# Retention ahead of two mixtures of experts, one core: weights in quarters, one per chunk; q scaled last; constants in two loads; five products of zeros at the start

### What is the reference?

```python
# retention, B=4 batches, H=8 heads, S=768 steps, D=64
gamma = 1.0 - 2.0 ** (-5.0 - np.arange(H))
for t in range(S):
    state = gamma * state + outer(k[:, :, t], v[:, :, t])
    y[:, :, t] = 1 / sqrt(D) * (q[:, :, t] @ state)
x = y as (3072, 512)
# soft mixture, 8 experts, 4 slots each, w1 (8, 512, 1024), w2 (8, 1024, 512)
logits = x @ phi                      # phi (512, 32)
slot_input = softmax(logits, tokens).T @ x
slot_out[e] = relu(slot_input[e] @ w1[e]) @ w2[e]
x = softmax(logits, slots) @ slot_out
# routed mixture: each token to the nearest of 8 experts, two layers of the same sizes
```

### What was edited?

Five edits, all in the first stage.

1. Weights of slots 0 to 4 come as quarters of 512 KB, one behind each chunk from n = 2 to n = 21. The wait for such a slot is for all four (`in_slot`).
2. In the queue of loads q and k of chunk n+1 now stand ahead of v of chunk n. SyncE's loop over batches is unrolled.
3. `scale_q` of chunk n+2 is VectorE's last step of chunk n, where it was its second.
4. The constants come in two loads: ident, causal, qf and kf (352 columns, 176 KB) first; the rest (431.5 KB) behind q and k of chunk 0. The two bf16 copies are made behind chunk 23's logits.
5. TensorE multiplies zeros five times (128x128 by 128x256) after VectorE's first memset and before it waits for the constants. The results are overwritten.

```diff
-for _name, _n in (("ident", P), ("causal", P), ("strict", P), ("ones", P), ("rep", P), ("qf", CH * H),
-                  ("kf", CH * H), ("own", E * SL), ...
+for _name, _n in (("ident", P), ("causal", P), ("qf", CH * H), ("kf", CH * H), ("strict", P), ("ones", P),
+                  ("rep", P), ("own", E * SL), ...
+EARLY = _C["strict"][0]
+FIRST = 5
+QUARTERS = 4
...
         @block.sync
-            sp.dma_start(cst[:, :], consts).then_inc(consts_in, 16)
+            sp.dma_start(cst[:, 0:EARLY], consts[:, 0:EARLY]).then_inc(consts_in, 16)
...
-            def load_batch(b, between={}):
-                for c in range(CH):
-                    n1 = CH * b + (c + 1)
-                    for t, src, used, arrived in ((0, q, qs_ready, q_in), (1, k, ks_ready, k_in), (2, v, y_ready, v_in)):
-                        sp.wait_ge(used, n1)
-                        sp.dma_start(qkv[c % 3][t].rearrange("p (h d) -> p h d", h=H),
-                                     src[ds(b, 1), :, c * P:(c + 1) * P, :].rearrange("o h p d -> (o p) h d")
-                                     ).then_inc(arrived[c % 3], 16)
-                    if c in between:
-                        load, e = between[c]
-                        load(e)
+            def load_chunk(n, t, src, used, arrived):
+                b, c = n // CH, n % CH
+                sp.wait_ge(used, n + 1)
+                sp.dma_start(qkv[c % 3][t].rearrange("p (h d) -> p h d", h=H),
+                             src[b:b + 1, :, c * P:(c + 1) * P, :].rearrange("o h p d -> (o p) h d")
+                             ).then_inc(arrived[c % 3], 16)
+
+            def quarter_w1(e, slot, at):
+                sp.dma_start(W[:, slot * SLOT + at * F:slot * SLOT + (at + 1) * F], w1[e, at * P:(at + 1) * P, :]
+                             ).then_inc(w_in[slot], 16)
+
+            def quarter_w2(e, slot, at):
+                per = KF // QUARTERS
+                sp.dma_start(W[:, slot * SLOT:(slot + 1) * SLOT].rearrange("p (k d) -> p k d", k=KF)[:, at * per:(at + 1) * per, :],
+                             w2[e].rearrange("(k p) d -> p k d", p=P)[:, at * per:(at + 1) * per, :]).then_inc(w_in[slot], 16)
...
-            load_batch(0, {3: (first_w1, 0)})
-            with sp.Fori(1, B - 1) as b:
-                load_batch(b)
-            load_batch(B - 1, {0: (first_w2, 0), 3: (first_w1, 1)})
-
-            first_w2(1)
-            first_w1(2)
+            load_chunk(0, 0, q, qs_ready, q_in)
+            load_chunk(0, 1, k, ks_ready, k_in)
+            sp.dma_start(cst[:, EARLY:CONSTS], consts[:, EARLY:CONSTS]).then_inc(all_consts_in, 16)
+            for n in range(NT):
+                if n + 1 < NT:
+                    load_chunk(n + 1, 0, q, qs_ready, q_in)
+                    load_chunk(n + 1, 1, k, ks_ready, k_in)
+                load_chunk(n, 2, v, y_ready, v_in)
+                if 2 <= n < FIRST * QUARTERS + 2:
+                    slot, piece = (n - 2) // QUARTERS, (n - 2) % QUARTERS
+                    if slot % 2:
+                        quarter_w2(slot // 2, slot, piece)
+                    else:
+                        quarter_w1(slot // 2, slot, piece)
             sp.wait_ge(logits_ready, NT)
...
         @block.vector
-            V.memset(acc[:, :], 0.0)
+            V.memset(acc[:, :], 0.0).then_inc(zeros_ready, 1)
...
-            V.tensor_copy(strictb[:, :], const("strict"))
-            V.tensor_copy(onesb[:, :], const("ones"))
...
-                if not last:
-                    dve.wait_ge(qkT_ready, n + 2)
-                    scale_q(b, c + 2)
                 if not first:
                     copy_logits(n - 1)
                 if c % CH < CH - 1:
...
                         V.tensor_copy(R[1], up).then_inc(state_ready, 1)
+                if not last:
+                    dve.wait_ge(qkT_ready, n + 2)
+                    scale_q(b, c + 2)
...
             copy_logits(NT - 1)
+            dve.wait_ge(all_consts_in, 16)
+            V.tensor_copy(strictb[:, :], const("strict"))
+            V.tensor_copy(onesb[:, :], const("ones"))
...
         @block.tensor
+            pe.wait_ge(zeros_ready, 1)
+            for _ in range(5):
+                mm(psA[:, 0:DM // 2], acc[:, 0:P], acc[:, 0:DM // 2], start=True, stop=True)
             pe.wait_ge(consts_in, 16)
...
             chunk(0, 0, first=True)
             pe.wait_ge(z_out[0], 16)
             pe.wait_ge(phis_in, 48)
+            pe.wait_ge(all_consts_in, 16)
...
+            def in_slot(slot, g):
+                return 16 * (g + (QUARTERS if slot < FIRST else 1))
...
-                pe.wait_ge(w_in[2 * u], 16 * (g + 1))
+                pe.wait_ge(w_in[2 * u], in_slot(2 * u, g))
...
-                    pe.wait_ge(w_in[2 * u + 1], 16 * (g + 1))
+                    pe.wait_ge(w_in[2 * u + 1], in_slot(2 * u + 1, g))
```

More of the change, by code:

```diff
@@ L34 @@
 _at = 0
-for _name, _n in (("ident", P), ("causal", P), ("strict", P), ("ones", P), ("rep", P), ("qf", CH * H),
-                  ("kf", CH * H), ("own", E * SL), ("et", E), ("it", TT), ("tile_no", NT),
+for _name, _n in (("ident", P), ("causal", P), ("qf", CH * H), ("kf", CH * H), ("strict", P), ("ones", P),
+                  ("rep", P), ("own", E * SL), ("et", E), ("it", TT), ("tile_no", NT),
                   ("places", 3 * E), ("lane", P), ("own_lane", 1)):
@@ L181, in retention_two_mixtures @@
         am2 = am.rearrange("p (r j) t -> p r j t", r=2)
-        consts_in = sem("consts_in")
+        consts_in, all_consts_in, zeros_ready = sem("consts_in"), sem("all_consts_in"), sem("zeros_ready")
         small_in = sem("small_in")
@@ L1431, in constants @@
     put("causal", p[:, None] <= p[None, :])
-    put("strict", p[:, None] < p[None, :])
-    put("ones", 1.0)
-    put("rep", p[:, None] % SL == p[None, :] % SL)
     gamma = 1.0 - 2.0 ** (-5.0 - np.arange(H, dtype=np.float64))
@@ L1438, in constants @@
     put("kf", (gamma[None, None, :] ** -s).reshape(P, CH * H))
+    put("strict", p[:, None] < p[None, :])
+    put("ones", 1.0)
+    put("rep", p[:, None] % SL == p[None, :] % SL)
     put("own", np.broadcast_to((np.arange(SL)[None, :] // SPE == np.arange(E)[:, None]).reshape(1, E * SL), (P, E * SL)))
```

### Where does the old version spend its time?

The page is one execution under the profiler, slowest core; times in us unless marked ns, Lnnn a source line. Parts: engine busy times, 40 slices in busy tenths (PEclk is TensorE's granted clock), DMA queues, the critical chain, the costliest instruction groups (busy, mean ns, idle before and its releaser), DMA issues.

```text
span 410.2 us, 8477 instructions
## 1 busy us (share of the span) xinstructions
PE 350.3 (85%) x3221; PEld 268.6 (65%) x3222; DVE 137.7 (34%) x242; ACT 135.8 (33%) x222; POOL 106.3 (26%) x111
## 2 busy tenths in 40 slices
PE   2969999999697949989878445999999999999990
PEld 1858888888586823444434313888888888888880
DVE  2424444444143455211111499621222210222200
ACT  4324444444242540221120016352444332244210
POOL 4211121122121100400000004565545444552320
PEclk9989999999899977998985558999999999999996
DMA  9996787777989949999990092011111111111110
GB/s 204 225 282 133 163 169 153 152 155 182 254 230 246 375 171 399 312 403 399 398 348 3 2 343 92 17 66 67 64 40 59 58 44 58 64 48 44 54 55 29
DMA packets 93859, 67.27 MB, mean 164 GB/s; under 512 B 76968, under 2 KB 77048, under 8 KB 93824
## 3 DMA queue, kind: packets, MB, share of 16 engines
q1 hardware_dynamic: 89712, 57.25, 48.2%
q0 software_dynamic: 4096, 9.53, 6.5%
q10 hardware_dynamic: 16, 0.02, 0.0%
HBM read 58.91 MB, written 7.88 MB: 163 GB/s over the span
## 4 chain that ended last, share of the span: by engine, by line
PE 74%; DMA 12%; DVE 6%; issue 3%; ACT 1%; POOL 1%; SPq 1%; DVEq 0%; POOLq 0%
PE ps L1284 29%; PE psAB L1062 6%; PE psAB L1088 5%; DMA W<-in_moe_w_dram 5%; DMA W<-in_q_dram 5%; PE ps L1175 3%; PE ps L1361 3%; PE psAB L1094 3%; PE ps L1025 3%; PE psAB L1275 3%; PE ps L1167 3%; PE ps L1078 2%; PE ps L1028 2%; PE psAB L1142 2%; PE ps L1041 2%
## 5 line engine op out<-in xcount | busy, mean ns | idle before, releaser
L917 DVE SCALAR_TENSOR_TENSOR h_low<-psAB,h_high 128x1024 fp32r<-128x1024 f32 x24 | 28.3, 1220 | 98.3 <-ACT h_high L479 98.2
L567 POOL TENSOR_TENSOR W<-W,cst 128x512 f32<-128x512 f32 x24 | 25.1, 1044 | 105.7 <-PE ps L1078 76.0
L698 DVE TENSOR_TENSOR W<-psAB,cst 128x1024 f32<-128x1024 f32 x24 | 29.4, 1225 | 55.7 <-PE psAB L1062 55.7
L602 POOL DMA_INDIRECT part<-token_rows,token x24 | 23.3, 971 | 88.9 <-DVE token L873 78.0
L491 ACT ACTIVATE yout<-ps,gates 128x512 f32<-128x512 f32 x24 | 16.6, 690 | 88.0 <-PE ps L1284 86.4
L1284 PE MATMUL ps<-w_high,h_high 128*128 x176 | 44.6, 395 | 0.0
L1284 PE MATMUL ps<-w_low,h_high 128*128 x176 | 43.6, 390 | 0.0
L1284 PE MATMUL ps<-w_high,h_low 128*128 x176 | 43.5, 389 | 0.0
L608 POOL DMA_INDIRECT out_dram<-yout,target x24 | 24.3, 1011 | 62.1 <-ACT yout L491 61.5
L1284 PEld LDWEIGHTS ps<-w_low,h_high 128*128 128x128 f32 x176 | 33.0, 188 | 7.1 <-issue 0.2
L1284 PEld LDWEIGHTS ps<-w_high,h_low 128*128 128x128 f32 x176 | 33.0, 188 | 6.9
(11 more groups left out here) (203 smaller groups left out, 464.3 us busy)
## 6 DMA issues: line engine op xcount, KB each, us to landing
W<-in_moe_w_dram SPq DMA_DIRECT2D x16, 2048.0 KB, 15.9
W<-in_q_dram SPq DMA_DIRECT2D x24, 256.0 KB, 4.1
W<-in_k_dram SPq DMA_DIRECT2D x24, 256.0 KB, 4.3
W<-in_v_dram SPq DMA_DIRECT2D x24, 256.0 KB, 3.3
W<-in_moe_w_dram SPq DMA_DIRECT2D x2, 1024.0 KB, 6.0
w_raw<-in_moe_w_dram SPq DMA_DIRECT2D x4, 512.0 KB, 9.9
token_rows<-rows POOLq DMA_DIRECT2D x4, 384.0 KB, 11.0
cst<-consts_dram SPq DMA_DIRECT2D x1, 607.5 KB, 3.7
```

Source lines behind the costliest of these rows:

```text
L567: nc.gpsimd.tensor_tensor(ks[c % 2].rearrange("p (h d) -> p h d", h=H), qkv[c % 3][1].rearrange("p (h d) -> p h d", h=H), fac, ALU.mult).t ...
L602: nc.gpsimd.indirect_dma_start(out=srt[v], out_offset=None, in_=token_rows, in_offset=bass.IndirectOffsetOnAxis(ap=token[:, WT * i + v:WT ...
L698: V.tensor_tensor(am, psA[:, :].rearrange("p (h t) -> p h t", h=H), const("causal").unsqueeze(1).broadcast_to([P, H, P]), ALU.mult).then_i ...
L917: V.scalar_tensor_tensor(h_low[u][:, part_of], psAB[:, part_of], 0.0, h_high[u][:, part_of].bitcast(fp32), ALU.max, ALU.subtract).then_inc ...
```

### How long did it take before?

| | us |
|---|---|
| median of 3 runs | 413.34 |
| lowest, highest | 413.05, 417.23 |
| profiled execution | 412.13 |
| its span, first to last instruction | 410.2 |

### What happened to the run time?

Faster: a run takes 4.0% less time than it did.

The changed kernel takes 397.0 us, the median of four executions (395.55 to 399.92), against 413.19 for the kernel before. The ratio is 0.960 with an interval of 0.951 to 0.970: faster, by 16.2 us. Forecast were 397.5 us and 15.8 us saved.

The account below looks back on a forecast made before the run. No single bound: TensorE bounds retention from 36 to 96 us, weight loads the stretch 190 to 211, plus stalls and a slow start. 3.2 + 12.95 - 0.36 = 15.8 us off 413.34 gives 397.5 us, range 395.5 to 399.

Parts of the forecast that it names:

- the stalls (12.95 us): Retention: three excesses, at chunks 1 to 3, 16 to 18 and 19 to 20, go if loads keep pace; 12.95 us gained.
- no q waits behind more than 0.5 MB: Load queue in retention: with weights in quarters a q waits behind at most 524 KB, 1.33 us at 395 GB/s.
- rival B: Retention: loads become the bound at 5.15 to 5.49 us a chunk, 1 to 7 us lost, 398.5 to 404.5 us; chance 0.22.
- My 1.04: Retention loads: assumed factor on the 4.86 us a chunk from pure rates, giving 5.05 us, level with TensorE.
- the 1.13 of the 98 to 112 row: Profile stretch 98 to 112 us: 14 us against 12.4 by pure rates, an upper bound of 5.49 us per chunk.
- The DMA share: Sign in retention: DMA share near 1, at about 255 GB/s.
- rival C: Weight quarters: each has an uncovered serial part, eating the gain from 1.1 us on; 432 us at 2.0 us; slower side chance 0.02.
- Start (3.2 us): First chunk: state's update of chunk 0 starts at 11.5 instead of 14.69 us, 3.2 us gained if the clock is up.
- rival A: First chunk: clock stays at 1.2 GHz, update at 13.6, only 1.1 us gained, total 399.6 us; chance 0.13.
- q scaled last (0 us): VectorE's chunk steps: moving the 0.69 us scaling last costs nothing; a late q delays only the next transposes.
- cover of 1.5 us: Retention: scaling ends about 1.4 us after L1088 starts, transposes wanting it start about 2.9 us after; 1.5 us between.
- Copies at the end (0.36 us): Behind the last logits copy: the two bf16 copies, formerly hidden, now stand before the reduction; 0.36 us lost.
- rival D: Behind retention: the gain is given back because loads set the end of the 190 to 211 stretch; 405 to 413 us; chance 0.04.

Follow-up runs that it names:

- the eighths: Changed kernel with each weight quarter cut into two loads of 256 KB, 40 loads instead of 20: 393.85 us in one execution, retention 114.80 us.
- the first experiment: Changed kernel with weights again as whole 2 MB loads behind chunks 3, 18, 21 and 23: 396.63 us, median of four, ratio 0.962.
- the run with filling: Changed kernel with four more products of zeros, while TensorE waits for k of chunk 0 and for ScalarE's copies: 397.09 us in one execution.

### Why was the prediction right, and where its steps were not?

- **What bounds, and the stalls (12.95 us).** Right in size: retention went from 127.64 to 114.79 us, 12.85. Every distance between logits copies is now 4.0 to 5.3 us, and idle time of VectorE for q is gone from the steady part. Wrong in why. The step "no q waits behind more than 0.5 MB" gave the whole term to the quarters and mentioned the order in half a sentence. The runs show that one edit is enough for most of it: 114.90 us of retention with order alone, 115.71 with quarters alone, 118.44 with late scaling alone. What I had not worked out is which q stands behind the load in the new order: that of the next chunk, wanted 5.14 us later, which is about what 2 MB cost.
- **Room on the loads (rival B).** Two quarters per chunk ran at 6.33 to 6.40 against 6.19 by the pure rates, a factor of 1.02 to 1.03. My 1.04 was a guess and close to it; the 1.13 of the 98 to 112 row was too high, likely because the load had not yet begun in part of that stretch. The DMA share, which I had near 1 as a sign of this, was 1.18 and had been 1.32 before at 223 GB/s, so it does not tell the room. The rival did not come in the changed kernel, and it was near: some runs with two of the three edits have its small waits.
- **A serial part per load (rival C).** Refuted by the eighths at the size that would have hurt: 20 more loads, no change. The page DMA: Bandwidth & Descriptors of the Trainium skill (Anatomy of one DMA) has a fixed 2.0 us per load. The page fits it on loads issued from GpSimd and puts most of it down to waiting for completion, which I had not weighed for SyncE's loads. Beside other loads in flight no more than about 0.18 us of it per load can be there. The run that keeps the rule of at least 1 MiB per load (Rules for kernel authors), with whole 2 MB loads, had 116.28 us of retention against 114.79: no gain.
- **Start (3.2 us).** The mis-sized term: 1.68 us by the update of chunk 0, 1.18 by the first logits copy. So the two large terms came to 12.85 + 1.18 = 14.03 us where I had 16.15. Two things fell short. The clock came up and went down again, which is neither the forecast nor rival A in full; where it held, the update was at 11.57, as forecast (11.5), and without zeros at 13.91 (A had 13.6); but one run with the zeros had 14.03. And k of chunk 1 was at 10.63, not 9.8, 0.8 us late by a rate from the old start; why is not settled (with one load of constants it came at 9.64).
- **q scaled last (0 us).** No cost in the steady part, but 0.69 us was the wrong duration. It now takes 1.24 us on the mean of 21, because it starts while GpSimd scales k. Of the cover of 1.5 us some 0.9 are left; near the first chunk there is less (the scaling ends at 15.91, the mask of chunk 1 starts at 16.24 and the transposes of that q at 16.48).
- **Copies at the end (0.36 us).** The reduction started 0.23 us behind the last logits copy before and 0.37 after: 0.14 us. I added the second copy's full 0.22, and the engine starts the next instruction 0.13 us after the last.
- **What follows (rival D).** The weight loads behind retention are issued at 133.57 instead of 147.59, and the load-bound stretch ended as much earlier: 197.73 against 211.6. Nothing was given back.
- **Sum.** Of 16.15 us by the last logits copy, 14.03 came in the profiled execution, which as a whole moved by 12.2 and not by 15.8. It was the slowest of the four. That the median moved by 16.2 us, 0.4 from the forecast, is in part luck of the later stages, whose spread is larger than the error (below): with 13.9 us from retention and the copies, about 2 us of the median's move have no term in the prediction.

### What carries over to other kernels?

When a queue is served in order, ask for each large load which small one stands behind it and when that one is wanted; moving the small one ahead can do what cutting the load into pieces does. Count the room left on the loads at the rates of each kind of load, by chunk: here the sum of 223 and 395 GB/s held within 4%. When several edits go against one stall, take each alone before crediting one of them, and measure by a stretch that repeats, not by the total.

### What was not expected of the hardware?

VectorE and GpSimd slow each other. Both scalings read two tensors of SBUF. By line and form, VectorE from 20 to 130 us: with order alone (q second), then the changed kernel (q last); the columns are busy us, mean ns, and idle before:

```profile
L693 DVE TENSOR_TENSOR W<-W,cst 128x512 f32<-128x512 f32 x20 | 13.9, 693 | 3.5 <-PE ps L1041 1.2 <-DMA W<-in_q_dram 0.3
```

```profile
L697 DVE TENSOR_TENSOR W<-W,cst 128x512 f32<-128x512 f32 x21 | 26.0, 1239 | 0.0
```

The same operation takes 693 or 1239 ns; GpSimd's keeps its 1.04 us. For the scaling at 14.52 GpSimd had started at 14.32 and worked until 15.36; so 0.84 of the 1.39 us lie beside it. The other way round it is GpSimd that pays: in the first experiment VectorE scales at 34.10 and keeps 0.68 us, and GpSimd, from 34.39 on, takes 1.29. SBUF — State Buffer of the Trainium skill (Who interferes with whom) has this: a VectorE instruction with two SBUF inputs contends with a GpSimd instruction that reads SBUF, and the one that issued first goes first. The traces agree with it in both orders; the prediction did not look there.

TensorE's clock falls now and then in the soft mixture, with and without a wait for weights. The changed kernel's timeline (PE rows), and below it that of the run with eighths:

```profile
174.66 3.57 PE L1197 MATMUL ps<-W,X 128*32 128x512 f32 x16 [0.64 <-DVE X L802]
...
197.73 2.93 PE L1197 MATMUL ps<-W,X 128*32 128x512 f32 x16 [2.44 <-DMA W<-in_moe_w_dram]
200.59 3.62 PE L1189 MATMUL ps<-cst,X 128*128 128x32 f32 x16
204.86 3.64 PE L1197 MATMUL ps<-W,X 128*32 128x512 f32 x16 [0.64 <-DVE X L802]
```

```profile
199.07 1.97 PE L1192 MATMUL ps<-cst,X 128*128 128x32 f32 x16
202.18 1.92 PE L1200 MATMUL ps<-W,X 128*32 128x512 f32 x16 [1.14 <-DMA W<-in_moe_w_dram]
```

After 2.44 us of idle TensorE the last steps take 2.93, 3.62 and 3.64 us, the 1.2 GHz level; after 1.14 us of it they keep 1.97 and 1.92. From the last logits copy to the routed mixture this makes 105.33 us against 101.48; the kernel before had 106.27, with 2.32 us of idle time in the same place. The length of the wait does not decide it, though. The step at 174.66 is as slow behind the 0.64 us that stand before most such steps, while in the run with filling one keeps 1.92 us behind a wait of 2.77 (192.34), and in the first experiment one takes 2.87 behind 1.38 (202.06). What brings the clock down here stays open, and so does why the wait is longer in some executions.

The profiles of all kernels lie between 101.3 and 106.3 us in this stage. The spans of the four executions of the changed kernel lie between 393.7 and 398.0. Only one of them has a profile, so that this stage makes their spread is likely and not shown; the stage behind it takes 156.8 to 159.7 us over all profiles. A spread of this size hides everything under 2 us that was looked for here.
